# Attention and two mixture layers on one core: the first pair of heads is loaded to both halves and split in place

**Profiler page.** How to read it: one execution, slowest core, us unless ns; L and a number is a source line. 1 busy time by engine, 2 the same in 40 slices (tenths; PEclk the granted TensorE clock), 3 DMA queues, 4 the chain that set the end, 5 groups by cost and what they waited for, 6 DMA issues and landing times.

```text
span 860.4 us, 14029 instructions
## 1 busy us (share of the span) xinstructions
PE 828.6 (96%) x4716; PEld 763.4 (89%) x4716; DVE 534.6 (62%) x1102; ACT 436.7 (51%) x838; POOL 285.1 (33%) x367
## 2 busy tenths in 40 slices
PE   2999999999999999999999998999999999999995
PEld 2899999999978888888888887999999999999983
DVE  3899999999975546544554675654555464645521
ACT  1889887988864545534453544343424333343310
POOL 3778787878530000000000033422051322224031
PEclk8999999999999999999999999999999999999998
DMA  8787798777545324323332255474574755546031
GB/s 214 188 226 216 200 238 229 213 204 193 166 133 192 112 94 165 122 75 97 99 99 74 87 170 199 153 246 107 178 225 130 214 159 173 186 143 189 22 85 28
DMA packets 60432, 134.21 MB, mean 156 GB/s; under 512 B 9380, under 2 KB 12708, under 8 KB 60372
## 3 DMA queue, kind: packets, MB, share of 16 engines
q1 hardware_dynamic: 51988, 113.77, 45.1%
q0 software_dynamic: 7568, 18.18, 6.5%
q10 hardware_dynamic: 816, 1.50, 0.8%
HBM read 80.91 MB, written 28.23 MB: 127 GB/s over the span
## 4 chain that ended last, share of the span: by engine, by line
PE 94%; DVE 2%; DMA 1%; ACTq 1%; ACT 1%; issue 0%; POOLq 0%; SPq 0%; DVEq 0%
PE banks L1166 84%; PE banks L1214 7%; PE banks L1442 1%; PE banks L1422 1%; ACTq L934 1%; DMA k_lm<-bits 1%; DMA k_raw<-in_k_dram 0%; PE banks L1334 0%; DVE pT_l L1559 0%; DVE xT_l L1559 0%; DVE probs L1614 0%; PE banks L1383 0%; DVE o_sum L1851 0%; POOLq L66 0%; ACT probs L954 0%
## 5 line engine op out<-in xcount | busy, mean ns | idle before, releaser
L1166 PE MATMUL banks<-xT_h,experts 128*128 128x400 f32 (+2 forms) x576 | 152.0, 333 | 3.1 <-DVE xT_l L1559 3.1
L1166 PE MATMUL banks<-hT_h,experts 128*128 128x400 f32 (+1 forms) x448 | 116.0, 341 | 0.0
L1166 PEld LDWEIGHTS banks<-xT_h,experts 128*128 128x128 f32 x576 | 105.1, 190 | 4.1 <-DVE xT_l L1559 3.9
L1614 DVE TENSOR_SCALAR_CACHE_REDUCE probs<-banks 128x768 f32<-128x768 f32 x96 | 91.9, 957 | 21.6 <-PE banks L1166 17.4
L1112 ACT ACTIVATE hT_h<-banks 128x400 fp32r<-128x400 f32 (+2 forms) x64 | 29.8, 465 | 148.5 <-PE banks L1166 148.4
L963 ACT CAST pT_h<-banks 128x384 fp32r<-128x384 f32 x192 | 83.2, 486 | 34.4 <-PE banks L1214 34.2
L954 ACT ACTIVATE probs<-probs,neg_max 128x768 f32<-128x768 f32 x96 | 91.1, 949 | 17.2 <-DVE probs L1614 15.5
L855 POOL DMA_INDIRECT x_sorted<-x_all,sl_lo x12 | 12.4, 1036 | 263.5 <-issue 249.9
L1559 DVE SCALAR_TENSOR_TENSOR pT_l<-banks,pT_h 128x384 fp32r<-128x384 f32 x192 | 97.0, 547 | 4.2 <-ACT pT_h L963 3.9
L1166 PE MATMUL banks<-xT_l,experts 128*128 128x400 f32 (+2 forms) x288 | 96.1, 334 | 0.0
L1939 DVE SCALAR_TENSOR_TENSOR hT_l<-banks,hT_h 128x400 fp32r<-128x400 f32 (+2 forms) x64 | 33.5, 523 | 95.6 <-ACT hT_h L1112 95.6
(11 more groups left out here) (241 smaller groups left out, 1842.0 us busy)
## 6 DMA issues: line engine op xcount, KB each, us to landing
stage_all<-in_moe_w_dram SPq DMA_DIRECT2D x64, 512.0 KB, 4.4
wi_raw<-in_moe_w_in_dram SPq DMA_DIRECT2D x48, 256.0 KB, 3.0
wo_raw<-in_moe_w_out_dram SPq DMA_DIRECT2D x48, 256.0 KB, 2.7
x_sorted<-empty_row SPq DMA_DIRECT2D x7, 1548.0 KB, 6.5
xs<-x_sorted SPq DMA_DIRECT2D x14, 403.1 KB
k_hh<-k_pair_h SPq DMA_DIRECT2D x28, 192.0 KB
q_raw<-in_q_dram SPq DMA_DIRECT2D x8, 384.0 KB, 5.1
k_raw<-in_k_dram SPq DMA_DIRECT2D x8, 384.0 KB, 5.6
```

What stands on the lines that cost most here:

```text
L1166: ins = mm(o, lhsT, rhs, start=first and n == 0, stop=last and n == len(pairs) - 1)
L1614: nc.vector.tensor_scalar(probs[i].rearrange("p (h n) -> p h n", h=2), banks[:, g % 2 * 2:g % 2 * 2 + 2, 0:HALF], MASKED, None, ALU.min, A ...
```

**Timings so far.**

| | us |
|---|---|
| time before, median of 3 | 862.03 (861.89 to 862.06) |
| the profiled execution, its own time | 862.35 |
| its span in the profile | 860.4 |
| TensorE busy (share of the span) | 828.6 (96%) |
| VectorE busy | 534.6 (62%) |
| ScalarE busy | 436.7 (51%) |
| GpSimd busy | 285.1 (33%) |
| mean granted TensorE clock | 0.988 |

**Reference program.**

```python
def _attn_ref(q, k, v, proj):              # (2, 8, 768, 64), proj (64, 6)
    q_bits = (np.einsum('bhsd,dk->bhsk', q, proj) > 0).astype(np.int64)
    k_bits = (np.einsum('bhsd,dk->bhsk', k, proj) > 0).astype(np.int64)
    powers = 2 ** np.arange(n_bits)
    q_bucket = np.sum(q_bits * powers, axis=-1)
    k_bucket = np.sum(k_bits * powers, axis=-1)
    mask = q_bucket[:, :, :, None] == k_bucket[:, :, None, :]
    scores = scale * np.matmul(q, k.transpose(0, 1, 3, 2))
    scores = np.where(mask, scores, -1000000000.0)
    scores = scores - np.max(scores, axis=-1, keepdims=True)
    attn = np.exp(scores)
    attn = attn / (np.sum(attn, axis=-1, keepdims=True) + 1e-09)
    return np.matmul(attn, v)

# then: h = x @ w_in; x = (h * clip(h + 3, 0, 6) / 6) @ w_out      (1536 x 512, 2048 wide)
# then, for each token, the two best of 8 experts by noisy gates, each
#   relu(x @ w1[e]) @ w2[e], weighted by a softmax over the two     (1024 wide)
```

**Patch.** Four things are done, all visible in the diff.

- q and k of the first pair are loaded one head at a time, each head to both halves of the partitions (`first_q`, `first_k`), from SyncE's queue and, for k of head 0, from ScalarE's. ScalarE writes the high parts directly into `k_hh` and `q_hl`, VectorE overwrites the half that holds low parts, and GpSimd writes the copy for `q_hm`. The transfers that placed these parts are gone.
- The hash of the first pair is made for each head by itself, from a third, doubled block of the projection; the bits are written by VectorE straight into the operand tiles, and ScalarE multiplies those of k. Head 0 comes before the first scores, head 1 within the first three units.
- The low part of the general projection, needed for the second pair's hash, is moved behind the first units.
- `keep_awake` lets TensorE transpose the identity into a bank that nobody reads: 32 times before the first hash, 14 times before the first scores, and 22 times ahead of the first expert's matmuls.

```diff
--- before.py
+++ after.py
@@ -144,6 +144,10 @@
...
             bits = sb("bits", [P, S], FP32, phase)
+            both_q = sb("both_q", [P, P], FP32R, phase)
+            both_k = sb("both_k", [P, P], FP32R, phase)
+            rest_q = sb("rest_q", [D, P], FP32R, phase)
+            wanted_q = sb("wanted_q", [P, 1], FP32, phase)
...
@@ -155,12 +159,16 @@
...
             o_part = [sb(f"o_part{i}", [P, HALF], FP32, phase) for i in range(2)]
-            proj_f = o_part[0][:, 0:2 * P].rearrange("p (s n) -> p s n", s=2)
+            proj_f = o_part[0].rearrange("p (s n) -> p s n", s=3)
...
+        with ExitStack() as phase:
+            first_q = [q_raw, sb("first_q", [P, S], FP32, phase)]
+            first_k = [k_raw, sb("first_k", [P, S], FP32, phase)]
...
@@ -569,17 +580,19 @@
...
             sp.dma_start(proj_f, proj).then_inc(proj_loaded, 16)
-            load_all(0)
-            sp.wait_ge(q_high, 1)
-            first_q(0)
-            first_q(1)
-            sp.wait_ge(bits_ready, 2)
-            sp.wait_ge(pads_zeroed, 2)
-            for h in range(2):
-                sp.dma_start(q_hm[0][h][D:KMASK, :].bitcast(FP32), bits[h * 32:h * 32 + 2 * NBITS, :]) \
-                    .then_inc((first_placed, aug_ready[0])[h], 16)
+            def load_head(raw, src, h, loaded):
+                for at in (slice(0, D), slice(D, P)):
+                    sp.dma_start(raw[h][at, :], src[0, h * D:(h + 1) * D, :]).then_inc(loaded[h], 16)
+
+            load_head(first_q, q_in, 0, first_q_loaded)
+            sp.wait_ge(first_k_loaded[0], 32)
+            sp.wait_ge(first_q_loaded[0], 32)
+            load_head(first_k, k_in, 1, first_k_loaded)
+            load_head(first_q, q_in, 1, first_q_loaded)
             load(v_raw, v_in, 0, v_loaded)
-            sp.wait_ge(k_split, 1)
+            sp.wait_ge(first_q_low, 1)
+            sp.wait_ge(first_q_copied, 1)
+            sp.wait_ge(first_k_low, 1)
             load_all(1)
...
@@ -722,33 +735,43 @@
...
-            for tiles in (k_lm[0], q_hm[1], k_lm[1]):
+            def zero_pads(tiles, done):
                 pool.wait_ge(ident_ready, 4)
                 for h in range(2):
                     last = nc.gpsimd.memset(tiles[h][D:P, :].bitcast(FP32), 0.0)
-                last.then_inc(own_pads if tiles is q_hm[1] else pads_zeroed, 1)
+                last.then_inc(done, 1)
...
+            def first_copy(h):
+                pool.wait_ge(first_q_loaded[h], 32)
+                nc.gpsimd.tensor_scalar(q_hm[0][h][0:D, :], first_q[h][0:D, :], -SCALE, 0.0, ALU.mult, ALU.add) \
+                    .then_inc(first_q_copied, 1)
+
+            zero_pads(k_lm[0], pads_zeroed)
+            first_copy(0)
+            zero_pads(q_hm[1], own_pads)
+            zero_pads(k_lm[1], pads_zeroed)
+            first_copy(1)
...
@@ -917,28 +943,26 @@
...
         def _(act):
+            for at in (slice(0, D), slice(D, P)):
+                act.dma_start(first_k[0][at, :], k_in[0, 0:D, :]).then_inc(first_k_loaded[0], 16)
             act.wait_ge(proj_loaded, 16)
+            nc.scalar.copy(both_k, proj_f[:, 2, :]).then_inc(both_high, 1)
+            nc.scalar.activation(both_q, proj_f[:, 2, :], ACT.Copy, scale=-1.0).then_inc(both_high, 1)
+
+            def first_highs(h):
+                act.wait_ge(first_k_loaded[h], 32)
+                nc.scalar.copy(k_hh[0][h], first_k[h]).then_inc(first_k_high, 1)
+                act.wait_ge(first_q_loaded[h], 32)
+                nc.scalar.activation(q_hl[0][h], first_q[h], ACT.Copy, scale=-SCALE).then_inc(first_q_high, 1)
+
+            first_highs(0)
+            act.wait_ge(first_k_bits, 1)
+            nc.scalar.activation(k_lm[0][0][D:KMASK, :], k_lm[0][0][D:KMASK, :].bitcast(FP32), ACT.Copy, scale=BIG) \
+                .then_inc(first_k_spread, 1)
+            first_highs(1)
             for i in range(2):
                 nc.scalar.activation(proj_h[:, i, :], proj_f[:, i, :], ACT.Copy, scale=(-1.0, 1.0)[i]) \
                     .then_inc(proj_high, 1)
-
-            act.wait_ge(q_loaded, 16)
-            nc.scalar.activation(q_pair_h, q_raw, ACT.Copy, scale=-SCALE).then_inc(q_high, 1)
-            act.wait_ge(k_loaded, 16)
-            nc.scalar.copy(k_pair_h, k_raw).then_inc(k_high, 1)
-            act.wait_ge(k_high, 1)
...
-                for tiles, row, part in ((k_hh, 0, k_pair_h), (k_hh, D, k_pair_h), (k_lm, 0, k_pair_l)):
-                    if part is k_pair_l:
-                        act.wait_ge(k_split, 1)
-                    act.dma_start(tiles[0][h][row:row + D, :].bitcast(FP32),
-                                  part[h * D:(h + 1) * D, :].bitcast(FP32)) \
...
-            act.wait_ge(pads_zeroed, 2)
-            act.wait_ge(k_bits_ready, 1)
-            for h in range(2):
-                act.dma_start(k_lm[0][h][D:KMASK, :].bitcast(FP32), bits[KROW + h * 32:KROW + h * 32 + 2 * NBITS, :]) \
...
@@ -984,6 +1008,10 @@
                             load_small()
 
                         exps(n, m, g)
+                        if is_first(m) and g == 1:
+                            act.wait_ge(first_k_bits, 2)
+                            nc.scalar.activation(k_lm[0][1][D:KMASK, :], k_lm[0][1][D:KMASK, :].bitcast(FP32),
+                                                 ACT.Copy, scale=BIG).then_inc(k_bits_ready, 1)
                         if copy_in(m, g):
                             copy_o(m, g - 7)
                         if not is_first(m) or g >= 1:
@@ -1166,16 +1194,31 @@
...
-            def first_hashes():
-                for i, (high, low, split) in enumerate(((q_pair_h, q_pair_l, q_split), (k_pair_h, k_pair_l, k_split))):
-                    pe.wait_ge(split, 1)
-                    for half, bank in enumerate((MISC, PVB)):
-                        cols = slice(half * HALF, (half + 1) * HALF)
-                        ins = products(banks[:, bank, 0:HALF],
-                                       [(proj_h[:, i, :], high[:, cols]), (proj_h[:, i, :], low[:, cols]),
-                                        (proj_l[:, i, :], high[:, cols])], i == 0, i == 1)
-                        if i == 1:
-                            ins.then_inc(hash_ready, 1)
+            def keep_awake(bank, times):
+
+                for _ in range(times):
+                    nc.tensor.transpose(banks[:, bank, 0:P], ident, ident)
+
+            def first_k_hash(h):
+                pe.wait_ge(first_k_high, h + 1)
+                for n, pair in enumerate(((both_k, k_hh[0][h]), (both_k[0:D, :], k_lm[0][h][0:D, :]))):
+                    if n == 1:
+                        pe.wait_ge(*((first_k_low, 1) if h == 0 else (k_split, 1)))
+                    for half in range(2):
+                        ins = mm(banks[:, (TURNED, PVB)[h] + half, 0:HALF], pair[0], pair[1][:, half * HALF:(half + 1) * HALF],
+                                 start=n == 0, stop=n == 1)
+                ins.then_inc(hash_ready, 1)
+
+            def first_q_hash(h):
+                pe.wait_ge(first_q_high, h + 1)
+                pe.wait_ge(*((first_q_low, 1) if h == 0 else (q_split, 1)))
+                if h == 1:
+                    pe.wait_ge(first_k_bits, 2)
+                for half in range(2):
+                    cols = slice(half * HALF, (half + 1) * HALF)
+                    ins = products(banks[:, PVB + half, 0:HALF],
+                                   [(rest_q, q_hl[0][h][0:D, cols]), (both_q, q_hl[0][h][:, cols])])
+                ins.then_inc(first_q_hashed, 1)
...
@@ -1245,9 +1288,14 @@
                     .then_inc(norm_ready, 1)
 
             pe.wait_ge(ident_ready, 2)
-            pe.wait_ge(proj_ready, 2)
-            first_hashes()
-            pe.wait_ge(first_placed, 16 * QK_DMAS // 2)
+            keep_awake(2, 32)
+            pe.wait_ge(both_ready, 2)
+            first_k_hash(0)
+            first_q_hash(0)
+            keep_awake(2, 14)
+            pe.wait_ge(first_q_copied, 1)
+            pe.wait_ge(bits_ready, 1)
+            pe.wait_ge(first_k_spread, 1)
             scores(0, 0, 0, 0, True)
 
             def body(m):
@@ -1262,12 +1310,19 @@
 
                                 pe.wait_ge(*placed(r2, m + (1 if r2 == 1 else 2)))
                             if is_first(m) and g + 1 == RUN:
-                                pe.wait_ge(*placed(0, 1))
+                                pe.wait_ge(first_q_copied, 2)
+                                pe.wait_ge(bits_ready, 2)
+                                pe.wait_ge(k_bits_ready, 1)
                             scores(n + 1, (g + 1) % 2, r2, c2, is_first(m) and g == 0)
+                        if is_first(m) and g == 0:
+                            first_k_hash(1)
+                        if is_first(m) and g == 1:
+                            first_q_hash(1)
                         half = hash_in(m, r, c)
                         if half is not None:
                             if half == 0:
 
+                                pe.wait_ge(proj_ready, 2)
```

(115 more changed lines are left out.)

6 lines of the change are left out of this document (1 added, 5 removed).

**Predicted.** It took the opening to be bound by a chain of loads, splits, placing transfers and bits, not TensorE, and the expert phase by the clock. Sum: 862.0 - 5.3 - 1.3 = 855.4 us, range 853.0 to 858.3.

**After the run.** The edit hardly moved the run time (-0.23%).

The change made the kernel slightly faster: a median of 861.18 us over 20 runs (858.39 to 862.25) against 862.44 us (860.93 to 863.74) for the kernel before in 20 runs of the same series. The ratio is 0.9977, with a 95% interval of 0.9969 to 0.9984: about 2.0 us gained, where 6.6 us had been forecast. The time lies above the forecast range, which ended at 858.3 us, and so does the fastest single run.

What follows compares the result with a forecast made beforehand.

Steps and rivals of the forecast that it cites:

- 5.3 us from the opening: Opening: first clamp 7.6 us earlier, less 2.6 us of added work, plus 0.3 us from first scores; net 5.3 us.
- the low part of the projection: Four steps after the first clamp: the projection's low parts add 0.5 us there, where VectorE and ScalarE are full.
- The first clamp at 13.1 us: Opening: without the first pair's placing transfers, the first clamp starts near 13.1 us instead of 20.74, 7.6 us earlier.
- the loads as unchanged at 786 KB: Opening: loads stay the same 786 KB, so the first halves land near 5.7 us.
- 2.6 us of head 1's work in the next units: Four steps after the first clamp: head 1's bits and the projection's low parts add 1.05 + 1.05 + 0.5 us.
- First scores at full clock: Opening, first scores: running them at full clock gives back 0.3 us.
- The expert phase, 1.3 us: First expert: 22 transposes fill the 3.57 us gap; 24 matmuls take about 3.2 us, not 4.9; gain capped at 1.3.
- That what is won before 29 us passes through: After the opening: TensorE is full from 29 us on, so the net 5.3 us reaches the final time.

**Why the prediction was wrong.**

**The forecast.** It said 855.4 us, as 5.3 us from the opening and 1.3 us from the expert phase. Measured were 861.18 us, a ratio of 0.9977, about 2.0 us gained. The direction was right and the size was not. The 20 runs lie in a lower group of eight (858.4 to 859.4 us) and an upper group of twelve (860.6 to 862.3 us), and both lie above the forecast. The late first clamp is in the traces of both groups; what parts the two traces comes first here.

**The main cause: work moved in front of the other engine.** The forecast priced the low part of the projection, moved behind the third clamp, at the 0.5 us that it takes alone. It did not ask what GpSimd does there. In a trace of the upper group (861.80 us, here called the upper trace) the two instructions took 1.90 us instead of 0.49: GpSimd had begun its subtraction `k_pair_l` at 23.35 us, VectorE reached the pair at 23.62 us, and its first instruction ended at 25.31 us, 0.14 us after GpSimd's. TensorE stood idle for 2.02 us, its granted clock then fell to half (1.2 of 2.4 GHz) for 3.4 us, and the seventh clamp started at 31.39 us, against 31.18 us in the kernel before. All 5.6 us by which that run's first clamp was early were gone. In a trace of the lower group (858.78 us, the lower trace) VectorE came first, at 23.06 us against 23.52, and the same seventh clamp started at 28.40 us.

Who comes first was not left to the two engines alone. In the upper trace TensorE was at half clock from about 19.3 to 22.7 us, ahead of the stall, which made VectorE 0.6 us later at the pair than in the lower trace, and GpSimd was not delayed. Of the 3.3 us that the upper trace loses to the lower one between the third and the seventh clamp, that stretch has 0.9, the step with the stall 1.4, and the half clock behind it 1.0.

With nothing but the pair moved ahead of the first clamp, the kernel took 859.20 us in the median of five runs (ratio to before 0.9959, interval 0.9946 to 0.9973), no run was above 860.2 us, where 19 of 32 runs of the changed kernel lie at 860.6 us or above, and the pair took 0.49 us. So the stall is shown in the traces, and its share in the time is borne out by five runs. That it makes the whole upper group is not shown: with GpSimd's two copies held back as well, and the pair still moved, the kernel took 860.97 us, and seven of eleven runs were at 860.8 us or above.

The Trainium skill states the rule behind this ("SBUF — State Buffer", section "Who interferes with whom"): a VectorE instruction with two inputs in SBUF contends with a GpSimd instruction that reads SBUF, the ports they share are "an exclusive lock", and the order of issue decides which of the two is held up. The traces here agree: the pair takes 0.49 us alone and 1.90, 1.74, 2.14 and 1.12 us in four traces where it meets a GpSimd instruction that reads SBUF, and each time the held instruction ends 0.14 to 0.15 us after GpSimd's. It works the other way too: a GpSimd copy of 0.82 us that began 0.37 us after a low part of VectorE took 1.27 us. The clamps, which read PSUM, keep their 0.96 us beside the same subtractions, and a low part beside a GpSimd memset takes 0.95 us.

**The first clamp at 13.1 us.** It started at 15.48 us in the lower trace, a gain of 5.25 us and not 7.6, and at 15.13 us in the upper. This step failed in every trace taken, and it is why even the lower group misses the forecast. The largest term is a load. The forecast counted the loads as unchanged at 786 KB, but that is head 0 alone; with each head loaded to both halves of the partitions, head 1 needs as much again, its loads are issued only after head 0's have landed, and its q was there at 13.0 us. ScalarE finished that high part at 13.87 us and not at 12.1: 1.8 of the 2.4 us. Head 0's own load was late as well, with ScalarE starting at 6.63 us instead of 5.7. The last low part was taken at 0.96 us and took 1.25 us, as it came behind a GpSimd copy: 0.3 us. In the lower trace the clamp then waited another 0.33 us for TensorE, which had begun the scores at half clock. With the pair moved ahead, making the copies wait as well brought every low part back to 0.96 us and the first clamp forward by 0.54 us, but that kernel was not faster (860.97 us), so this part of the loss is seen in the trace and not confirmed in the time. For the load no run was made; its 1.8 us are read from the traces.

**2.6 us of head 1's work in the next units.** This step was right in size for the lower trace: from the first to the seventh clamp it gives back 2.5 us (5.25 to 2.8 us). With head 1's hash and bits cut to 8 columns of a half, the first four clamps took 5.0 us instead of 6.7, so 1.7 us of it are head 1's work, and the kernel took 858.58 us. In the upper trace 5.8 us were given back.

**First scores at full clock.** This missed in the lower trace: the 14 transposes ran at half clock themselves, 3.19 us, and the scores started at 14.2 us with the clock still at half, which rose only at 14.8 us. In the upper trace it came true: the 14 took 1.69 us, the scores started at 12.8 us, and the first clamp was 0.35 us earlier. The opening's transposes have their worth all the same: without all 46 the kernel took 862.47 us, about 1.1 us more by the ratios, which is not clear of the spread, and the fourth clamp came 2.3 and 2.9 us later than in the two traces of the changed kernel.

**The expert phase, 1.3 us.** Right within 0.1 us. The 24 matmuls went from 4.91 to 3.45 us at a granted clock of 1.00, and 1.2 us of it arrived at the end. Without the 22 transposes they took 4.97 us and the kernel 862.23 us, 1.4 us more by the ratios, with intervals that overlap.

**That what is won before 29 us passes through.** Nearly right. TensorE is full from there on, but 0.6 us of the 2.9 us faded slowly over the attention, with no wait that explains it. This stays open.

**The sum.** In the upper trace: 5.6 us at the first clamp, -0.2 at the seventh, -0.8 at the last clamp of the attention, and 1.2 us from the experts give the 0.4 us between the spans of 860.4 us (before) and 860.0 us. In the lower trace 5.25, 2.8, 2.3 and 1.2 us give the 3.4 us between 860.4 and 857.0 us, to 0.1 us.

**What to carry to other kernels.**

Work that is moved off the path is not priced by its length but by what runs on the other engine at its new place; here two instructions of 0.25 us each, put beside a GpSimd subtraction that reads SBUF, took 1.4 us longer, and with the half clock before and behind them that trace lost 3.3 us. A load that is split up is to be priced to its last piece. A profile of one run can hide all this: when the runs of a kernel lie in two groups, take a trace of each before explaining the median. And a gain at the first step of a pipeline is to be read again some units later, where the moved work has been paid for.

**What the runs showed of the hardware that was not expected.**

- VectorE instructions with both operands in SBUF stretch from 0.49 to 1.90 us (two of them) and from 0.95 to 1.42 us (one) beside GpSimd instructions that read SBUF and began first; one that reads PSUM, and one beside a GpSimd memset, don't. The one that is held ends a fixed time after GpSimd's: 0.14 to 0.15 us for the 128x128 instructions (six cases in five traces), 0.80 to 0.81 us for the 64x768 ones, in all six traces in which one was held.
- After a gap of 2.02 us of TensorE the granted clock was 0.51 for the next 3.4 us although TensorE was busy all that time. It also fell with shorter gaps ahead of it: at 19.3 us in that same trace, after gaps of 0.80 and 1.04 us that ended at 16.2 and 18.2 us, and at 21.6 us with the projection's low part moved, after a gap of 1.00 us that ended at 19.2 us. The same 3.57 us gap ahead of the first expert costs 1.5 us without filler transposes, and nothing that shows with 22 of them in it.
- A transpose of the identity took 0.117 us in the expert gap (22 in 2.57 us, granted clock 1.00) and 0.228 us before the first scores (14 in 3.19 us, clock 0.50). The opening's 32 took 5.15 us, between 3.7 and 7.3 us by those two paces, so they ran partly at half clock, although the view shows 1.00 for that stretch.
- Having run the 32 did not always hold the clock. Of the six traces of kernels with them, three show the clock at half from about 11.4 us on, during the 14 transposes that follow the hash (3.05 to 3.19 us for the 14), and three show it full there (1.69 us).
